# Issuing the terms of two products in turn into two PSUM banks

## The diff under test

A helper `alternating` issues the three terms of two products in turn: first term of one, first of the other, and so on. It is used for m6 with m2, for m7 with m3, and for the two halves of a narrow product wherever both are issued together. The waits of the second product of a pair now stand before the first matmul of the pair; all other waits, the order of the pairs and the other engines' programs stay.

```diff
--- before.py
+++ after.py
@@ -367,6 +367,15 @@
                                        stop=last and n == len(terms) - 1, skip_group_check=True)
             return ins
 
+        def alternating(one, two):
+
+            for n, (a, d) in enumerate(((HI, HI), (LO, HI), (HI, LO))):
+                ends = []
+                for out, w, x, first, last in (one, two):
+                    ends.append(nc.tensor.matmul(out, w[a], x[d], start=first and n == 0, stop=last and n == 2,
+                                                 skip_group_check=True))
+            return ends
+
         block = ctx.enter_context(nc.Block())
 
 
@@ -627,7 +636,11 @@
                     pe.wait_ge(x_lo_done, 7 * Q.g + c + 1)
                 w = w7[:, place7(Q.ph, Q.q), :, part, :]
                 x = xp[:, place_x(Q.g, c), :, 0:Q.cols]
-                return products(out, [(w[:, HI], w[:, LO])], [(x[:, HI], x[:, LO])], first, True)
+                return out, (w[:, HI], w[:, LO]), (x[:, HI], x[:, LO]), first, True
+
+            def alone(part):
+                out, w, x, first, last = part
+                return products(out, [w], [x], first, last)
 
             def m1(Q):
                 if Q.s == 0:
@@ -639,44 +652,43 @@
                         pe.wait_ge(tile11_made, hidden_before(Q.s))
                     else:
                         pe.wait_ge(act11_done, Q.s)
-                wide(Q, 0, 0, banks(Q.s)[0], True).then_inc(m1_done, 1)
+                alone(wide(Q, 0, 0, banks(Q.s)[0], True)).then_inc(m1_done, 1)
 
             def m5(Q):
                 if Q.s == 0:
                     pe.wait_ge(first_lo_done, 2)
                 else:
                     pe.wait_ge(tile12_made, Q.s)
-                wide(Q, 3, 2, banks(Q.s)[1], True).then_inc(m5_done, 1)
-
-            def m6(Q):
+                alone(wide(Q, 3, 2, banks(Q.s)[1], True)).then_inc(m5_done, 1)
+
+            def m6_m2(Q):
                 pe.wait_ge(seeded, Q.s + 1)
-                wide(Q, 5, 3, banks(Q.s)[0], False).then_inc(m6_done, 1)
-
-            def m2(Q):
-                wide(Q, 2, 1, banks(Q.s)[2], False).then_inc(c11_done, 1)
-
-            def m7(Q):
+                six, two = alternating(wide(Q, 5, 3, banks(Q.s)[0], False), wide(Q, 2, 1, banks(Q.s)[2], False))
+                six.then_inc(m6_done, 1)
+                two.then_inc(c11_done, 1)
+
+            def m7_m3(Q):
                 pe.wait_ge(u4_made, Q.s + 1)
-                wide(Q, 4, 4, banks(Q.s)[0], False).then_inc(m7_done, 1)
-
-            def m3(Q):
-                wide(Q, 1, 5, banks(Q.s)[1], False).then_inc(c12_done, 1)
+                seven, three = alternating(wide(Q, 4, 4, banks(Q.s)[0], False), wide(Q, 1, 5, banks(Q.s)[1], False))
+                seven.then_inc(m7_done, 1)
+                three.then_inc(c12_done, 1)
 
             def m4(Q):
                 pe.wait_ge(c22_made, Q.s + 1)
-                wide(Q, 6, 6, banks(Q.s)[0], False).then_inc(c21_done, 1)
+                alone(wide(Q, 6, 6, banks(Q.s)[0], False)).then_inc(c21_done, 1)
 
             def narrow(Q, t, f, g, halves, first, last):
 
                 if Q.i == 0:
                     pe.wait_ge(wo_lo_done, 2 * WO_FIRST[Q.b, Q.ph] + f + 1)
+                if first and 0 in halves:
+                    pe.wait_ge(evacuated[t], Q.g)
+                parts = []
                 for n in halves:
-                    if first and n == 0:
-                        pe.wait_ge(evacuated[t], Q.g)
                     w = wo[:, place_wo(f), :, n * P:(n + 1) * P]
-                    ins = products(acc[:, t, n, 0:Q.cols], [(w[:, HI], w[:, LO])], [(gp[:, g, HI, 0:Q.cols], gp[:, g, LO, 0:Q.cols])],
-                                   first, last)
-                return ins
+                    parts.append((acc[:, t, n, 0:Q.cols], (w[:, HI], w[:, LO]),
+                                  (gp[:, g, HI, 0:Q.cols], gp[:, g, LO, 0:Q.cols]), first, last))
+                return alone(parts[0]) if len(parts) == 1 else alternating(*parts)[1]
 
             BOTH = range(CK)
 
@@ -730,15 +742,13 @@
             for Q in quads:
                 before = quads[Q.s - 1] if Q.s > 0 else None
                 after = quads[Q.s + 1] if Q.s + 1 < TOTAL else None
-                m6(Q)
-                m2(Q)
+                m6_m2(Q)
                 if before is not None:
                     if before.ph == "A":
                         down22(before)
                     else:
                         out1(before)
-                m7(Q)
-                m3(Q)
+                m7_m3(Q)
                 if Q.ph == "A":
                     if before is not None:
                         if before.ph == "A":
```

## What the kernel has to compute

```python
def _attn_ref(q, k, v, tau):
    qn = q / (np.linalg.norm(q, axis=1, keepdims=True) + 1e-06)
    kn = k / (np.linalg.norm(k, axis=1, keepdims=True) + 1e-06)
    s = kn.transpose(0, 2, 1) @ qn / tau
    s = s - s.max(-1, keepdims=True)
    a = np.exp(s)
    a /= a.sum(-1, keepdims=True) + 1e-09
    return (v @ a).astype(np.float32)

def _moe_ref(x, w_in, w_out):            # w_in 256 x 2048, w_out 2048 x 256
    h = x @ w_in
    g = h - np.tanh(h)
    return (g @ w_out).astype(np.float32)

def _moe2_ref(x, w_gate, w_val, w_out):  # w_gate, w_val 256 x 1536, w_out 1536 x 256
    gate = 1.0 / (1.0 + np.exp(-(x @ w_gate)))
    val = x @ w_val
    return (gate * val @ w_out).astype(np.float32)
```

## Baseline

| | |
|---|---|
| median of 3 runs | 2155.78 us (2155.16 to 2157.63) |
| profiled execution | 2155.2 us, span 2153.4 us |
| TensorE matmuls | 2141.8 us busy (99%), 9613 matmuls |
| TensorE weight loads | 1802.5 us (84%) |
| VectorE (DVE) | 1419.7 us (66%) |
| ScalarE (ACT) | 1300.3 us (60%) |
| chain that ended last | 98% TensorE |
| granted TensorE clock | 0.999 of full speed |

### Profiler output for the unedited kernel

One profiled execution on the slowest core, in us unless ns is written; L12 is line 12 of the kernel. 1 busy time (PEld: TensorE's weight loads), 2 busy tenths in 40 slices (PEclk: granted clock), 3 DMA queues, 4 the chain that ended last, 5 costly groups with the idle time before them and its releaser, 6 DMA issues.

```text
span 2153.4 us, 27746 instructions
## 1 busy us (share of the span) xinstructions
PE 2141.8 (99%) x9613; PEld 1802.5 (84%) x9613; DVE 1419.7 (66%) x2147; ACT 1300.3 (60%) x2204; POOL 320.7 (15%) x471
## 2 busy tenths in 40 slices
PE   9999999999999999999999999999999999999999
PEld 7788888888988888888898888888898888888888
DVE  7676656666866666666557777777786665666654
ACT  6676656665765555554557666666676555455554
POOL 0532121121660000000053000000067000000000
PEclk9999999999999999999999999999999999999999
DMA  8101211111111010110111101101111101011000
GB/s 317 44 19 56 69 49 60 58 57 64 45 62 40 1 40 1 40 37 1 64 40 52 40 1 40 40 1 37 59 45 62 36 4 40 1 40 35 3 20 18
DMA packets 58108, 93.54 MB, mean 43 GB/s; under 512 B 4464, under 2 KB 32624, under 8 KB 57968
## 3 DMA queue, kind: packets, MB, share of 16 engines
q1 hardware_dynamic: 57968, 91.77, 12.5%
HBM read 67.11 MB, written 24.64 MB: 43 GB/s over the span
## 4 chain that ended last, share of the span: by engine, by line
PE 98%; DVE 1%; ACT 1%; DMA 0%; issue 0%; POOL 0%; SPq 0%; DVEq 0%
PE ring L366 52%; PE acc L366 42%; PE acc L547 2%; PE ring L547 2%; PE ring L608 1%; DMA qk_raw<-k 0%; ACT w_raw L822 0%; ACT out_sb L991 0%; DVE xp L1229 0%; PE ring L574 0%; SPq L377 0%; ACT work L929 0%; DVE raw L1221 0%; DVE gp L1290 0%; DVE s_sb L1146 0%
## 5 line engine op out<-in xcount | busy, mean ns | idle before, releaser
L366 PE MATMUL ring<-xp,w 128*128 128x512 f32 (+1 forms) x5040 | 1269.9, 387 | 1.6 <-DVE ring L1236 1.6
L366 PEld LDWEIGHTS ring<-xp,w 128*128 128x128 f32 x5040 | 945.6, 188 | 180.2 <-DVE ring L1236 2.8
L366 PE MATMUL acc<-gp,wo 128*128 128x512 f32 (+1 forms) x4032 | 1032.5, 386 | 1.3 <-DVE gp L1290 0.6
L366 PEld LDWEIGHTS acc<-gp,wo 128*128 128x128 f32 x4032 | 755.9, 188 | 146.5 <-DVE gp L1290 2.9
L1244 DVE TENSOR_TENSOR work<-ring,work 128x512 f32<-128x512 f32 (+1 forms) x240 | 163.2, 680 | 244.8 <-PE ring L366 243.0
L969 ACT ACTIVATE gp<-work 128x512 fp32r<-128x512 f32 (+1 forms) x144 | 89.7, 623 | 316.9 <-DVE work L1270 316.9
L1236 DVE TENSOR_TENSOR ring<-ring,work 128x512 f32<-128x512 f32 (+1 forms) x240 | 165.1, 688 | 160.3 <-PE ring L366 155.9
L1290 DVE TENSOR_TENSOR gp<-work,gp 128x512 fp32r<-128x512 f32 (+1 forms) x240 | 169.0, 704 | 100.8 <-ACT gp L969 91.9
L1295 DVE TENSOR_TENSOR gp<-work,gp 128x512 fp32r<-128x512 f32 (+1 forms) x240 | 165.2, 688 | 102.7 <-ACT gp L977 102.7
L900 ACT ACTIVATE work<-ring 128x512 f32<-128x512 f32 (+1 forms) x240 | 141.1, 588 | 107.0 <-PE ring L366 106.9
L894 ACT ACTIVATE ring<-ring 128x512 f32<-128x512 f32 (+1 forms) x240 | 137.5, 573 | 16.9 <-PE ring L366 0.9
(11 more groups left out here) (105 smaller groups left out, 1525.9 us busy)
## 6 DMA issues: line engine op xcount, KB each, us to landing
raw<-v_t SPq DMA_DIRECT2D x20, 512.0 KB, 5.1
x_kept<-out_sb SPq DMA_DIRECT2D x20, 512.0 KB, 2.9
raw<-x_kept SPq DMA_DIRECT2D x20, 512.0 KB, 5.0
out_t<-out_sb SPq DMA_DIRECT2D x20, 512.0 KB, 3.0
wo_raw<-w_out SPq DMA_DIRECT2D x28, 256.0 KB, 3.0
qk_raw<-q SPq DMA_DIRECT2D x25, 256.0 KB, 2.7
qk_raw<-k SPq DMA_DIRECT2D x25, 256.0 KB, 2.9
qk_raw<-q SPq DMA_DIRECT2D x14, 384.0 KB, 7.3
```

What stands on the lines that cost most here:

```text
L366: ins = nc.tensor.matmul(out, w[c][a], x[c][d], start=first and n == 0, stop=last and n == len(terms) - 1, skip_group_check=True)
```

## A guess before measuring

The prediction took TensorE to bound the kernel. It summed 2155.8 us before, 36 us for late fourth products in 144 gated quads and 2 us for other quads to about 2194 us, range 2178 to 2210 us.

## Timing with the edit

The edit cost 1.3% of the run time.

The changed kernel takes 2184.69 us (median of 4 runs, 2184.33 to 2185.15) against 2155.47 us for the kernel before beside it: a ratio of 1.0134, 95% interval 1.0122 to 1.0146. It is slower by 29.2 us, inside the predicted range of 2178 to 2210 us and in the predicted direction; the forecast rise was 38 us. The profiled executions had a granted clock of 0.999 (before) and 1.000 (after) of full speed.

The account below looks back on a forecast made before the run.

Parts of the forecast that it names:

- alternating banks brings nothing: In TensorE's matmul stream: interval 0.225 us within one bank, 0.23 us across a change of bank, so no gain expected.
- c22 comes too late in the gated quads: Seventh product ends 0.45 us later against 0.25 us of slack, so the fourth product starts some 0.25 us late.
- all of this lateness reaches the end: Nothing recovers the delay within a gated quad: 144 x 0.25 = 36 us, restarting an emptied queue perhaps a little more.
- hidden quads and the sixth product are not exposed: In 96 hidden quads 0.93 us of slack covers 0.45 us; the sixth's consumer u4 has more narrow work before its waiter.
- the 1 or 2 us added for them: Quads with extra VectorE work may add 1 or 2 us; the forecast sum took 2 us.
- One reading: TensorE's idle time before products, read as 1.6 us in the whole span, supporting that TensorE bounds the kernel.
- The rival, weights loaded before the wait ends: Fourth product's weights load early, c22 at 1008.19 meets the product due at 1008.21: about 2157 us; within 0.2% given 0.06.

## Afterwards

### Why the prediction was right, and what was a little off

**The cause.** The change made the kernel 29.2 us slower (2184.69 against 2155.47 us, ratio 1.0134, interval 1.0122 to 1.0146) because the seventh product of each quad now ends two matmul slots, 0.45 us, later (a slot is the 0.227 us from the start of one matmul to the start of the next). VectorE's sum c22 reads that product, and the fourth product waits for c22. In the 144 gated quads only three narrow matmuls, 0.68 us, stand between the pair and the fourth product, which is too short. The weight loads waited for c22 for 43.2 us on 143 occasions, where it had been 0.5 us on one. Of the 43.2 us some 6 us are the ordinary distance between weight loads and some 9 us were made up after the wait (see below), which leaves the loss of 29 us. The gated quads lost 14.4 us in each of their two stretches and the hidden quads nothing. Four further kernels, with other orders of the same matmuls, tie the loss to this: the time depends on the slot on which the seventh product ends, among the six it shares with the third:

| seventh product ends on | what is alternated | over the kernel before (its medians beside these runs: 2155.47 and 2155.60 us) |
|---|---|---|
| slot 3 | all else | 0.8 us (not distinguishable from 0) |
| slot 4 | all else; the pair in part | 3.0 us |
| slot 5 (the change) | everything | 29.2 us |
| slot 5, as one block within the third product | nothing | 28.9 us |
| slot 6 | everything, third product first | 59.4 us |

**That alternating banks brings nothing: right.** The prediction read an interval of 0.225 us between matmuls into one bank and 0.23 us across a change of bank, and expected no gain. With 4608 matmuls alternated and the seventh and third products apart, the kernel took 2156.36 us against 2155.60 us (ratio 1.0002, interval 0.9992 to 1.0011). In the changed kernel six alternated narrow matmuls still take 1.36 us, as six in the old order did.

**The clock: not named in the prediction, and without a part in the result.** The profile grants TensorE full speed, 2.4 GHz, before and after (mean 0.999 and 1.000), although the weight loads of the changed kernel stand idle for 0.30 us in every gated quad. The Trainium skill, in "TensorE: Matmul & The Clock Gate", section "A second HAM failure mode: psum-queue depth-cycling", tells of another kernel that cycled through PSUM banks and whose engine idled often enough between groups for the clock to swing between levels. Nothing of the kind appears here: with 6048 of the 9613 matmuls issued in turn into two banks the granted clock is 1.0.

**That c22 comes too late in the gated quads: right, and well sized.** The prediction took 0.25 us of slack less 0.45 us of delay and 0.04 to 0.06 us from VectorE to TensorE (for which it showed no row), and said the fourth product's weights would be loaded some 0.25 us late. In the changed kernel they were due at 1012.33 and came at 1012.59, 0.26 us late, 0.05 us after c22 had ended.

**That all of this lateness reaches the end: the step that was off.** The prediction multiplied 0.25 us by 144, 36 us. The period of a gated quad grew from 7.48 to 7.68 us, by 0.20 us, and 144 x 0.20 = 28.8 us is the measured loss. The prediction said that nothing recovers the delay within a quad and that restarting might cost a little more; TensorE made up 0.06 us instead. It did so at one place, between the first two weight loads after the wait. In the steady stream two loads start 0.227 us apart. After the wait the second started 0.11 us after the first (at 1012.70 after 1012.59; the median of the 144 gated quads is 0.108 us), so it was 0.14 us late and not 0.26 us. The loads behind it came no faster than in the steady stream, and by the next quad the lateness was 0.20 us. With the seventh product on slot 4 the first load was 0.04 us late and the period 0.02 us longer. With it on slot 6 the second load again came 0.11 us after the first, so this gain does not grow with the wait: from slot 5 to slot 6 the time rose by 30.3 us, close to the full 32 us. This could have been foreseen: at the few places where the kernel before waits, its second load comes just as soon, as at 713.47 after 713.36 us, behind an idle time of 0.42 us:

```profile
713.36 0.30 PEld L366 LDWEIGHTS ring<-xp,w 128*128 128x128 f32 x2 [0.42 <-DVE ring L1236]
```

Why two loads can be so close together is not shown by any run. The Trainium skill, same page, section "Step-by-step: what each phase is for", says that the next weights are loaded while the present matmul runs. The trace agrees: in the stream each weight load starts 0.22 us before its matmul. After the wait the two start together in the profile, both at 1012.59.

**That hidden quads and the sixth product are not exposed: right; the 1 or 2 us added for them: not needed.** A hidden quad had 0.93 us between c22's end and the load that waits for it. The 0.45 us fit: over the hidden quads the changed kernel fell no further behind, and the shortest such time in it was 0.35 us, where a waiting load comes 0.05 us after c22. With everything but the seventh product alternated, which moves the sixth product just as the change does, 0.8 us remained, inside the noise. The two corrections, 0.05 us a quad too much and 2 us on top, make up the difference between the forecast 38 us and 29.2 us.

**One reading: narrower than it was said to be.** The prediction gave 1.6 us as TensorE's idle time before products in the whole span. That is the row of the 5040 wide matmuls alone; the waits of all matmuls add up to 7.6 us. At 0.4% of the span it changes nothing in the argument.

**The rival, weights loaded before the wait ends: did not happen.** It would have given about 2157 us. The loads stood idle for 0.30 us before the fourth product and were released by c22: in this kernel the wait held back the weight load as well as the matmul (first load at 1012.59, 0.05 us after c22 had ended at 1012.54).

### What to carry to other kernels

When a product's consumer is on another engine, count in matmul slots where the product's last matmul ends and where the waiting product's first weight load stands; interleaving two products of three matmuls moves the end of the first one from slot 3 to slot 5, and the stage with the fewest matmuls between decides. Take from the slack the time from the other engine's end to the released load: here 0.25 us less 0.05 us. Ending one slot of 0.227 us later cost 3 us in total, and each further slot cost 26 to 30 us over 144 quads. Before giving banks in turn to matmuls, read the interval with and without a change of bank from the rows there are: if it is the same, alternation has nothing to give.

### What the runs showed of the hardware

- Consecutive matmuls of 512 columns into the same PSUM bank and into two banks in turn keep the same interval of 0.227 us, and neither sharing the moving operand (the two narrow halves) nor changing it makes a difference.
- A busy share of 99% for TensorE covers a loss of 1.3%. The rows of its matmuls last 0.39 us and start 0.227 us apart, so they overlap; the stall shows as 43.2 us of idle time of the weight loads, while the matmuls' own idle time for c22 reads 0.5 us.
- A weight load has a row of 0.188 us, and yet the second load after a wait starts 0.108 us after the first (median of the 144 gated quads; 0.227 us in the steady stream). The loads behind it are 0.23 us apart. TensorE made up 0.06 us of a delay of 0.26 us in this way.
- From the end of c22 on VectorE to the start of the weight load that waited for it 0.05 us passed.
- Idle times of 0.30 us of the weight loads in every gated quad left the granted clock at 1.0.
